# Attention, sparse experts and a two-layer feed-forward in one kernel: the pipeline of head pairs with four steps instead of five from scores to rows, and another order of all engines in its last steps

**Profiler page.** How to read it: one execution, slowest core, us unless ns; L and a number is a source line. 1 busy time by engine, 2 the same in 40 slices (tenths; PEclk the granted TensorE clock), 3 DMA queues, 4 the chain that set the end, 5 groups by cost and what they waited for, 6 DMA issues and landing times.

```text
span 896.9 us, 16210 instructions
## 1 busy us (share of the span) xinstructions
PE 869.2 (97%) x5888; PEld 735.0 (82%) x5893; DVE 538.5 (60%) x793; ACT 510.6 (57%) x911; POOL 180.5 (20%) x262
## 2 busy tenths in 40 slices
PE   8898988999999999999998999999999999999997
PEld 4787877777887778777877998998998898988996
DVE  4677765999999999999986553223224224224222
ACT  3677886888888888888885443223223223223222
POOL 8676774000010423300001002002002002001000
PEclk9999999999999999999999999999999999999999
DMA  7587666664567384711101002002001001000000
GB/s 203 166 255 219 190 209 250 219 223 159 198 237 292 85 295 138 237 53 50 37 24 47 1 1 71 1 1 70 0 0 57 13 0 39 31 0 30 7 1 35
DMA packets 44946, 92.94 MB, mean 104 GB/s; under 512 B 4632, under 2 KB 23944, under 8 KB 40784
## 3 DMA queue, kind: packets, MB, share of 16 engines
q1 hardware_dynamic: 34928, 44.26, 16.3%
q0 software_dynamic: 9952, 47.81, 15.1%
HBM read 72.97 MB, written 19.09 MB: 103 GB/s over the span
## 4 chain that ended last, share of the span: by engine, by line
PE 87%; DVE 5%; ACT 4%; issue 2%; DMA 1%; POOL 0%; SPq 0%; DVEq 0%; ACTq 0%; POOLq 0%
PE banks L908 73%; PE banks L954 2%; PE banks L847 2%; PE banks L752 1%; PE banks L915 1%; PE banks L825 1%; PE banks L760 1%; PE banks L789 1%; PE banks L801 1%; PE banks L973 1%; PE banks L723 1%; PE banks L819 1%; ACT pdin L1074 1%; PE banks L924 1%; ACT pdin L1085 1%
## 5 line engine op out<-in xcount | busy, mean ns | idle before, releaser
L1535 DVE TENSOR_TENSOR elo<-wslot,ehi 128x1024 fp32r<-128x1024 f32 x196 | 238.3, 1224 | 23.7 <-ACT ehi L1173 15.9
L1173 ACT ACTIVATE ehi<-wslot 128x1024 fp32r (+1 forms) x196 | 207.5, 1061 | 36.9 <-PE banks L908 34.4
L1619 DVE SCALAR_TENSOR_TENSOR fg<-fraw 128x384 f32<-128x384 f32 x96 | 53.5, 558 | 212.5 <-ACT fraw L1266 212.5
L1266 ACT ACTIVATE fraw<-banks 128x384 f32<-128x384 f32 x96 | 47.2, 492 | 228.4 <-PE banks L908 228.3
L908 PE MATMUL banks<-zhi,winhi 128*128 (+1 forms) x384 | 130.5, 340 | 0.2 <-issue 0.2
L908 PE MATMUL banks<-zhi,winlo 128*128 (+1 forms) x384 | 129.4, 337 | 0.0
L908 PE MATMUL banks<-zlo,winhi 128*128 (+1 forms) x384 | 129.0, 336 | 0.0
L908 PE MATMUL banks<-wouthi,fhi 128*128 128x512 f32 x288 | 113.1, 393 | 2.9 <-DVE flo L1624 2.9
L908 PE MATMUL banks<-wouthi,flo 128*128 128x512 f32 x288 | 113.9, 395 | 0.0
L908 PE MATMUL banks<-woutlo,fhi 128*128 128x512 f32 x288 | 113.7, 395 | 0.0
L908 PE MATMUL banks<-ehi,hThi 128*128 128x512 f32 x200 | 83.4, 417 | 2.8 <-DVE hTlo L1544 2.5
(11 more groups left out here) (219 smaller groups left out, 1428.9 us busy)
## 6 DMA issues: line engine op xcount, KB each, us to landing
wslot<-in_w POOLq DMA_DIRECT2D x24, 1024.0 KB, 6.4
wslot<-in_w SPq DMA_DIRECT2D x8, 1024.0 KB, 5.9
xr<-xs SPq DMA_DIRECT2D x25, 272.0 KB, 3.7
ys<-y_sb SPq DMA_DIRECT2D x25, 256.0 KB, 4.0
qb<-in_qT SPq DMA_DIRECT2D x16, 288.0 KB, 4.0
kb<-in_kT SPq DMA_DIRECT2D x16, 288.0 KB, 4.8
vq<-in_vtok SPq DMA_DIRECT2D x32, 144.0 KB
vwin<-in_vtok SPq DMA_DIRECT2D x16, 245.0 KB
```

The source lines that it names most:

```text
L1173: act.activation(ehi[:, ring_at(k), :], wslot[:, chunk_cols(offs[dt], matrix, half, c)], ACT.Copy).then_inc(s_ehi, 1)
L1266: act.activation(fraw[:, f % 2, :], banks[:, f % 2, 0:TB], ACT.Copy).then_inc(s_fhev, 1)
L1535: dve.tensor_tensor(elo[:, ring_at(k), :], wslot[:, chunk_cols(offs[dt], matrix, half, c)], ehi[:, ring_at(k), :].bitcast(F32), ALU.subtra ...
L1619: dve.scalar_tensor_tensor(out=fg[:, f % 2, :], in0=fraw[:, f % 2, :], scalar=0.01, in1=fraw[:, f % 2, :], op0=ALU.mult, op1=ALU.max).then ...
```

**Starting point.**

| what | value |
|---|---|
| time, median of 3 runs | 905.93 us (905.92 to 908.95) |
| the profiled execution's own time | 898.61 us |
| span in the profile | 896.9 us |
| PE (TensorE matmul) busy | 869.2 us, 97% |
| PEld (TensorE weight load) busy | 735.0 us, 82% |
| DVE (VectorE) busy | 538.5 us, 60% |
| ACT (ScalarE) busy | 510.6 us, 57% |
| POOL (GpSimd) busy | 180.5 us, 20% |
| chain that ended last | PE 87%, DVE 5%, ACT 4%, issue 2%, DMA 1% |

**Reference program.**

```python
def sm_attn(qq, kk, vv):                      # plain softmax attention
    s = scale * np.matmul(qq, kk.transpose(0, 1, 3, 2))
    a = np.exp(s - np.max(s, axis=-1, keepdims=True))
    return np.matmul(a / (np.sum(a, axis=-1, keepdims=True) + 1e-09), vv)

# q, k, v: (batch 4, heads 8, seq 576, head_dim 64), float32
q_d, k_d, v_d = means over groups of 4 tokens          # 144 tokens
out_up = np.repeat(sm_attn(q_d, k_d, v_d), 4, axis=2)
out_local = the same attention at full length, kept only where abs(i - j) < 4
attn_out = out_up + out_local
x = attn_out.transpose(0, 2, 1, 3).reshape(2304, 512)

# experts: 8 of them, each token goes to the one of the highest cosine
logits = xn @ en.T / tau
idx = np.argmax(logits, axis=1)
gate_w = softmax(logits)[np.arange(N), idx]
for e in range(8):
    mask = idx == e
    h = np.maximum(x[mask] @ w1[e], 0.0)      # 512 -> 1024
    out[mask] = gate_w[mask, None] * (h @ w2[e])

h = out @ w_in                                # 512 -> 2048
result = np.maximum(0.01 * h, h) @ w_out      # 2048 -> 512
```

**Patch.**

`LAG` becomes 4. `turn_first`, `outputs` and `turn_second` are now called in that order in one step: `turn_second` of pair s-2 instead of s-3, `outputs` of pair s-3 instead of s-4, rows of pair s-4 instead of s-5. The other engines and the choice of experts follow, one step earlier each. In the last steps the order differs: in step 16 the sums of the last pair stand ahead of the choice of the experts of a batch, in steps 16 to 18 its turns and copies stand ahead of rows, and the rows of the last pair are turned behind the loop, after three filler matmuls. ScalarE computes the sums of squares of batch 2 (`B - 2`) behind the loop, and those of batch 3 within the first two expert tiles, each with the Square activations unchanged. The gate arithmetic on VectorE and ScalarE and the writes of the gates move a tile or an expert later.

```diff
--- before.py
+++ after.py
@@ -55,7 +55,7 @@
 KD = SD // 2
 NQ = P
 NTOK = N // NQ
-LAG = 5
+LAG = 4
 NSTEP = NPAIR + LAG
 XW = NP_ * (P + E)
 TILES = [(b * S // NQ, (b + 1) * S // NQ) for b in range(B)]
@@ -614,8 +614,8 @@
                     pool_v(s - 1)
                 if s in (1, 2):
                     normalise(s - 1)
-                if s >= 11 and (s - 11) // NP_ < B - 2:
-                    b, k = divmod(s - 11, NP_)
+                if s >= 10 and (s - 10) // NP_ < B - 2:
+                    b, k = divmod(s - 10, NP_)
                     if k == 0:
                         indices(b)
                         scatter(b, 0, TILES[b][1] - TILES[b][0] - NP_ + 1)
@@ -675,14 +675,15 @@
                 load_quarter(e, 3)
                 landed(e, 2)
                 landed(e, 3)
+                if e == SLOTS:
+                    gp.wait_ge(s_ss, NTOK)
                 f0, f1 = NF * (e - SLOTS) // (E - SLOTS), NF * (e - SLOTS + 1) // (E - SLOTS)
                 gp.dma_start(winraw[:, f0:f1, :], win[:, f0:f1, :]).then_inc(s_fw, 16)
                 gp.dma_start(woutraw[:, f0:f1, :], wout[:, f0:f1, :]).then_inc(s_fw, 16)
-                if e == E - 3:
+                if e == E - 2:
                     put_gates(0, NSORT // 2)
-                if e == E - 2:
+                if e == E - 1:
                     put_gates(NSORT // 2, NSORT)
-                if e == E - 1:
                     gp.wait_ge(s_gput, 16 * NSORT)
                     gp.dma_start(row_gate[:, 0:NSORT, :], gates.rearrange("(t p) c -> p t c", p=NQ)).then_inc(s_gget, 16)
 
@@ -734,8 +735,8 @@
                 if g:
                     pe.wait_ge(s_sub, g)
                     pe.wait_ge(s_dexp, g)
-                if g >= 11 and (g - 11) % NP_ == 0:
-                    pe.wait_ge(s_pos, (g - 11) // NP_ + 1)
+                if g >= 10 and (g - 10) % NP_ == 0:
+                    pe.wait_ge(s_pos, (g - 10) // NP_ + 1)
                 q, k, qs, ks = qb[:, g % 3], kb[:, g % 3], qd[:, g % 3], kd[:, g % 3]
 
                 def mask(i, r, o, st, n, first):
@@ -881,20 +882,27 @@
                     warm(10, 5)
                 if s == 1:
                     turn_emb()
-                if s == NPAIR + 3:
-                    outputs(s - 4)
-                if 0 <= s - 5:
-                    turn_rows(s - 5, 0)
-                if 0 <= s - 3 < NPAIR:
-                    turn_second(s - 3)
+                if s == NPAIR + 1:
+                    turn_first(s - 2)
                 if 0 <= s - 4 < NPAIR - 1:
-                    outputs(s - 4)
-                if 0 <= s - 5:
-                    turn_rows(s - 5, 1)
+                    turn_rows(s - 4, 0)
+                if 0 <= s - 2 < NPAIR - 1:
+                    turn_first(s - 2)
+                if 0 <= s - 3 < NPAIR - 1:
+                    outputs(s - 3)
+                if s == NPAIR:
+                    ranks(B - 2, NPAIR - 1)
                 if 0 <= s - 2 < NPAIR:
-                    turn_first(s - 2)
-                if s >= 9 and (s - 9) % NP_ == 0 and (s - 9) // NP_ < B - 1:
-                    ranks((s - 9) // NP_, min(s, NPAIR - 1))
+                    turn_second(s - 2)
+                if s == NPAIR + 2:
+                    outputs(s - 3)
+                if 0 <= s - 4 < NPAIR - 1:
+                    turn_rows(s - 4, 1)
+                if s >= 8 and (s - 8) % NP_ == 0 and (s - 8) // NP_ < B - 2:
+                    ranks((s - 8) // NP_, s)
+            warm(3, 1)
+            turn_rows(NPAIR - 1, 0)
+            turn_rows(NPAIR - 1, 1)
             warm(12, 3)
             ranks(B - 1, NPAIR - 1)
             warm(5, 3)
@@ -1116,7 +1124,7 @@
 
             def sums_of_squares(b, j0, j1):
                 act.wait_ge(s_xr, 2 * NP_ * (b + 1))
-                sq = squares if b < B - 1 else squares_end
+                sq = squares if b < B - 2 else squares_end
                 for n in range(*TILES[b])[j0:j1]:
                     if n >= 2:
                         act.wait_ge(s_ss, n - 1)
@@ -1126,25 +1134,30 @@
             for s in range(NSTEP):
                 if s < NPAIR:
                     down_exp(s)
-                if 0 <= s - 4 < NPAIR:
-                    copy_down(s - 4)
+                if 0 <= s - 2 < NPAIR:
+                    copy_first(s - 2)
                 if s < NPAIR:
                     exp(s)
-                if s == NPAIR + 3:
-                    copy_rows(s - 5, 0)
-                if 0 <= s - 5:
-                    copy_rows(s - 5, 1)
-                if 0 <= s - 2 < NPAIR:
-                    copy_first(s - 2)
-                if 0 <= s - 4 < NPAIR and s != NPAIR + 2:
+                if 0 <= s - 4:
                     copy_rows(s - 4, 0)
-                if s >= 9 and (s - 9) // NP_ < B - 1:
-                    b, k = divmod(s - 9, NP_)
+                if s == NPAIR + 2:
+                    copy_down(s - 3)
+                if s == NPAIR:
+                    scale_down(s - 1)
+                if 0 <= s - 3 < NPAIR - 1:
+                    copy_down(s - 3)
+                if s >= 8 and (s - 8) // NP_ < B - 2:
+                    b, k = divmod(s - 8, NP_)
                     sums_of_squares(b, k, k + 1 if k + 1 < NP_ else MT)
-                if 0 <= s - 2 < NPAIR:
+                if s in (NPAIR, NPAIR + 1):
                     copy_second(s - 2)
-                if 0 <= s - 1 < NPAIR:
+                if 0 <= s - 4:
+                    copy_rows(s - 4, 1)
+                if 0 <= s - 2 < NPAIR - 2:
+                    copy_second(s - 2)
+                if 0 <= s - 1 < NPAIR - 1:
                     scale_down(s - 1)
+
 
             act.sem_inc(s_hev, 2)
 
@@ -1198,7 +1211,7 @@
             def tile(t, need, off, last):
 
                 round_h(t, 0)
-                if t == 2:
+                if t == 3:
                     act.wait_ge(s_gate, 2)
                     act.activation(gt2[:], gt2[:], ACT.Exp).then_inc(s_gate, 1)
                 if not last:
@@ -1232,6 +1245,12 @@
                 round_chunks(t + 1, range(0, HC), (off2,))
                 relu(t + 1, 0, chunk_no(t, 3 * HC))
                 quarter_here(need2, 2)
+                if t == 0:
+                    sums_of_squares(B - 1, 0, 2)
+                if t == 1:
+                    sums_of_squares(B - 1, 2, MT)
+                    act.wait_ge(s_ss, NTOK)
+                    act.activation(gt1[:], ss_all[:], ACT.Sqrt).then_inc(s_gate, 1)
                 round_chunks(t + 1, range(HC, 2 * HC), (off2,))
                 copy_y(t, chunk_no(t, 4 * HC))
                 return need2, off2
@@ -1240,10 +1259,8 @@
             act.wait_ge(s_wfirst[0], 64)
             for n, (matrix, _, half, c) in enumerate(FIRST):
                 act.activation(ehi[:, n, :], wslot[:, chunk_cols(0, matrix, half, c)], ACT.Copy).then_inc(s_ehi, 1)
-            sums_of_squares(B - 1, 0, MT)
+            sums_of_squares(B - 2, 0, MT)
             round_chunks(0, range(0, HC), (0,))
-            act.wait_ge(s_ss, NTOK)
-            act.activation(gt1[:], ss_all[:], ACT.Sqrt).then_inc(s_gate, 1)
             round_x(0)
             relu(0, 0, chunk_no(0, 0))
             round_chunks(0, range(HC, 2 * HC), (0,))
@@ -1410,7 +1427,7 @@
                 t0, t1 = TILES[b]
                 n, c = t1 - t0, cand[:, 0:t1 - t0, :]
                 dve.wait_ge(s_rank, b + 1)
-                dve.wait_ge(s_dexp, min(NP_ * b + 11, NPAIR))
+                dve.wait_ge(s_dexp, min(NP_ * b + 10, NPAIR))
                 link(dve.tensor_tensor(c, RANK[:, 0:n * E].rearrange("p (j e) -> p j e", e=E),
                                        run[:].unsqueeze(1).broadcast_to([NQ, n, E]), ALU.add))
                 link(dve.tensor_tensor(c, c, ohb[:, 0:n, :], ALU.mult))
@@ -1432,16 +1449,18 @@
                     softmax(s)
                 if s == 1:
                     copy_emb()
+                if s == NPAIR:
+                    sums(s - 1)
+                if s >= 8 and (s - 8) % NP_ == 0 and (s - 8) // NP_ < B - 1:
+                    choose((s - 8) // NP_)
                 if s >= 9 and (s - 9) % NP_ == 0 and (s - 9) // NP_ < B - 1:
-                    choose((s - 9) // NP_)
-                if s >= 10 and (s - 10) % NP_ == 0 and (s - 10) // NP_ < B - 1:
-                    place((s - 10) // NP_)
-                if 0 <= s - 1 < NPAIR:
+                    place((s - 9) // NP_)
+                if 0 <= s - 1 < NPAIR - 1:
                     sums(s - 1)
-                if 0 <= s - 4 < NPAIR:
-                    add_down(s - 4)
                 if s == NPAIR + 1:
                     add_v(s - 2)
+                if 0 <= s - 3 < NPAIR:
+                    add_down(s - 3)
             choose(B - 1)
             place(B - 1)
 
@@ -1577,9 +1596,9 @@
                 rest_of_chunks(t, range(3 * HC, 4 * HC), (off, off2))
                 rest_of_h(t, 1)
                 if t == 1:
+                    rows_in_order()
+                if t == 2:
                     gate_logits()
```

(2 more changed lines are left out.)

**Estimate beforehand.** TensorE was taken as close to the limit in the attention loop, so only its idle time could return: -2.5 - 1.0 - 0.5 + 0.4 = -3.6 us, giving 902.3 us, in a range of 897.5 to 907 us.

**Effect.** The edit hardly moved the run time (-0.42%).

| | median us | executions |
|---|---|---|
| before | 906.55 (904.96 to 908.95) | 13 |
| after | 903.29 (899.96 to 904.21) | 13 |

The ratio is 0.9958, with a 95% interval of 0.9949 to 0.9968: 3.3 us by the medians. The time lies within 0.5% of before and clear of its noise.

What follows compares the result with a forecast made beforehand.

Steps and rivals of the forecast that it cites:

- the change removes no matmul and can only fill TensorE's idle time: Attention loop, first 143 us of 897 us: TensorE is close to the limit, so only its idle time can return.
- half of TensorE's 5.5 us of waits in the steady steps would go: Steady attention steps: of TensorE's 5.5 us of waits in 95 us of loop, about 2.5 us go.
- the 9.3 us that VectorE waited for the second turn: Steady steps: VectorE's wait of 9.3 us over 11 steps should vanish, softmax 0.85 us earlier; only TensorE's waits count.
- 0.5 us from the filling: Pipeline filling of the attention loop: one step less gives perhaps another 0.5 us.
- 1 us from the last steps: Drain of attention: windows leave 0.94 + 0.70 us idle in 20 us; with the last pair ahead, 1 us gained.
- 0.4 us for the squares: Expert tiles 0 and 1: the last batch's squares, moved onto ScalarE, are charged 0.4 us.
- The price of the work, 3.6 us: Expert tiles 0 and 1: five pairs of instructions at 0.71 us add about 3.6 us to ScalarE.
- a ring of four chunks would hide most of it: Expert tiles: ScalarE feeds TensorE through four chunks, so about 3.6 us of added work is charged only 0.4 us.
- The way to the other side: Attention loop: turn_second waits for ScalarE's turn_first copy, 0.4 us in each of 16 steps, about 912 us; slower by over 0.5%: 0.11.

**Why the prediction came out right, and which of its terms did not.**

The forecast was 902.3 us, 3.6 us less than 905.93, most likely within 0.5% of before; measured were 903.29 us and a gain of 3.3 us (ratio 0.9958, 0.9949 to 0.9968). The mechanism was right: the change gives back idle time of TensorE and removes no work. That the size came out so close is luck: the gain was put too low by 3 to 4 us and the cost of the moved squares by 4 us, and the two errors cancel.

**The main cause.** The shorter lag and the new order of the last steps take 7 to 8 us off the time, and the sums of squares that moved into the first expert tiles give 4.4 us back. With the squares put back alone the kernel took 898.87 us, and 899.46 us a second time (ratios 0.9909 and 0.9912), so the rest of the change is worth 0.9% and the squares cost 0.0049 of 906.6 us. The ratios also split the gain, as an estimate that takes the parts to add up: about 5.3 us for the shorter lag and 2.9 us for the order of the last steps, where the forecast had 3.0 (2.5 in the steady steps, 0.5 in the filling) and 1.0. Put into the kernel before by themselves, the squares cost 2.7 us (909.32 us, ratio 1.0027).

**That the change removes no matmul and can only fill TensorE's idle time: right.** TensorE's busy time from 40 to 100 us rose from 57.0 to 60.00 of 60 us.

**That half of TensorE's 5.5 us of waits in the steady steps would go: too low.** All three of its waits, for VectorE's rows and places and for ScalarE's exponentials, went. TensorE's idle time in the 100 us from 20 to 120 us fell from 7.6 to 1.2 us, by windows of the kernel before and after. The reasoning that the 9.3 us that VectorE waited for the second turn does not count by itself was sound. What it missed is that TensorE's own waits could go altogether once the softmax, which feeds the chain through the sums to the rows, was released earlier. Whether that release or the earlier choice of experts did it was not taken apart by a run.

**0.5 us from the filling, 1 us from the last steps: both too low.** From 20 to 40 us TensorE's idle time fell from 2.60 to 0.73 us. With the last steps in plain order and everything else as in the new kernel it took 905.83 us, ratio 0.9990, so their order is worth about 2.9 us, some of it perhaps through the clock, whose mean was 0.987 to 0.992 there and 0.989 to 0.998 in the new kernel. The term was read from a profile of an execution of 898.61 us in which the last steps ran at full clock with 0.94 and 0.70 us of idle time in 20 us. In a profile of the same kernel at its usual time (906.50 us) TensorE was idle for 1.75 us, 0.85 us and 3.45 us in the three windows of 10 us from 120 us on. The difference between the profiled execution and the median, 7.3 us, was known beforehand. It lies in this stage: the first product of the first expert tile started at 154.49 us in the one and at 162.83 us in the other. So there was more to win there than the rows showed. The other side of this is that the old kernel, in its one execution with prompt completions and full clock, took 898.61 us, no more than the new order with the squares put back at its usual, disturbed last steps (898.87 us). What the new order would gain in an undisturbed execution no run shows.

**0.4 us for the squares: wrong by a factor of ten.** The price of the work, 3.6 us, was right; the step that failed is that a ring of four chunks would hide most of it. The work came as bursts. In expert tile 1 three squares, 1.28 us for loading the activation table and the square root kept ScalarE from rounding weights for 3.3 us (184.7 to 187.97 us). TensorE then waited 2.4 us, beside 0.55 us in tile 0. That stall of 3 us is the part that is shown: two more profiles with the same burst, the kernel before with the moved squares and the new kernel with plain last steps, have the same wait of 2.5 us and 3.0 to 3.1 us more behind the first product. In the profile of the new kernel the granted clock was also 0.50 for 3.4 us behind the wait, 1.7 us more by estimate; in the other two it stayed at 1.00. How many executions pay this is not known, so of the 4.4 us by the medians 1.4 are not accounted for, and the kernel before paid only 2.7 in all. Spread one per tile, the squares left 901.08 us: half of the loss came back, and 1.2 us of the rest is a wait right behind the square root. The table load was not in the sum at all; the diff showed the square root moving between weight conversions.

**The way to the other side, that the second turn would wait for ScalarE's copy of the first in the same step: it did not happen, but it was close.** Unedited there is no such wait between 30 and 115 us. The copy ends 0.7 us before the turn starts. With two more copies of 0.6 us a step the new loop became 4.3 us slower, and the old one 2.0 us.

**What stays open.** Behind 117 us many of TensorE's completions come 1.5 to 4.7 us late in both kernels, and the clock is at half for 3.4 to 13.7 us in the last steps of all profiles but the first. Holding back GpSimd's indirect scatters of two batches brought the completions back in time, in one profile; moving 2 MB of weight loads did not. But in the first profile of the kernel before (898.61 us) the same scatters ran and no outputs came late, so the scatters alone are not the cause. The clock could not be held: fillers cost 2 to 3 us (901.91 us), and removing one wait of 1.1 us changed nothing (899.94 us). Since the old kernel loses its clock in the same stage (means of 0.989 to 0.998 in both), the clock is not what sets the two apart.

**What to carry to other kernels.**

Deepen or shorten a pipeline by what the busiest engine waits for, and when that engine is full, stop: the next gain was in undoing a part of the change. Work that is moved "behind" a critical stage onto an engine that feeds the bottleneck through a ring should come in small pieces, and a function that needs another activation table brings its load along (1.28 us here). Before reading small idle times off a profile, compare the time of the profiled execution with the median; where they differ by more than the effect, profile again.

**What was not expected of the hardware.**

The granted clock fell around stretches in which TensorE had little to do: 0.77 of 4 us busy at 140 to 144 us in the kernel before, and 0.00 of 2 us at 190 to 192 us in the new one, where 3.4 us at 0.50 followed. But it did not always: behind the same wait of 2.5 us it stayed at 1.00 in two other profiles (the kernel before with the moved squares, and the new kernel with plain last steps), and in the new kernel 13.7 us at 0.50 followed 4 us in which TensorE was busy for 2.76 us. Four fillers at the head of each of four steps did not keep it up (means of 0.995 to 0.999).

In the last steps of attention semaphores of matmuls came up to 4.7 us after their last record, and ScalarE, VectorE and TensorE itself waited for them. With the scatters held back they came within 0.1 us, in one profile. In another, with the scatters running, they were on time as well, so what delays them is open.
